# The split of the next expert's w1 in quarters of its columns, between the parts of the first product

### Which function is being tuned?

```python
N, D, E, F = (3072, 384, 8, 1024)
for e in range(E):                       # first layer
    mask = e_idx == e                    # argmax of x @ w_gate + modality_bias[modality_id]
    h = np.maximum(x[mask] @ w1[e], 0.0)
    out[mask] = gate_w[mask, None] * (h @ w2[e])
...
for e in range(E):                       # second layer
    for k in range(2):
        mask = top2[:, k] == e
        h = np.maximum(x[mask] @ w1[e], 0.0)
        out[mask] += top2_w[mask, k, None] * (h @ w2[e])
```

### Which lines change?

`low_w1` and `split_w1` take a quarter q of the columns in all three blocks of rows (768 elements of a partition in place of 1536) and count the semaphores to 4 for an expert in place of 2. Each stands in its own branch on `change`: on ScalarE right behind `hidden_high(s, q)`, on DVE right behind `hidden_low(s, q)`. TensorE's part q waits for quarter q of its expert only. The very first w1 of the first layer, loaded in two pieces during the attention, keeps the halves under new names (`first_w1`, `first_low_w1`), which count by 2.

```diff
+        def w1_quarter(tile, at, q):
+            return tile[:, at:at + WSZ].rearrange("p (c f) -> p c f", c=CC)[:, :, q * F // 4:(q + 1) * F // 4]
...
-                    sp.wait_ge(s_w1lo[l], n * 2)
+                    sp.wait_ge(s_w1lo[l], n * 4)
...
+            def split_w1(l, n, q):
+
+                act.wait_ge(s_w1[l], loaded(l, n, 1))
+                act.activation(w1_quarter(weights, W1_HI, q), w1_quarter(w1_raw, 0, q), ACT.Copy).then_inc(s_w1hi[l], 1)
...
-                    for q in range(1, 4):
-                        hidden_high(s, q)
-                    with act.If(change > 0):
-                        act.wait_ge(s_h[l], s * 4 + 4)
-                        act.nop(nofuse=True)
-                        for a in range(2):
-                            split_w1(l, run + 1, a)
+                    for q in range(4):
+                        if q:
+                            hidden_high(s, q)
+                        with act.If(change > 0):
+                            split_w1(l, run + 1, q)
...
+            def low_w1(l, n, q):
+
+                dve.wait_ge(s_w1hi[l], n * 4 + q + 1)
+                dve.tensor_tensor(w1_quarter(weights, W1_LO, q), w1_quarter(w1_raw, 0, q),
+                                  w1_quarter(weights, W1_HI, q), ALU.subtract).then_inc(s_w1lo[l], 1)
...
                     hidden_low(s, 0)
-                    hidden_low(s, 1)
...
-                    hidden_low(s, 2)
-                    split_x(s + 1, 1 - u, 0)
-                    hidden_low(s, 3)
+                        for q in range(4):
+                            if q:
+                                hidden_low(s, q)
+                            if q == 3:
+                                split_x(s + 1, 1 - u, 0)
+                            with dve.If(change > 0):
+                                low_w1(l, run + 1, q)
...
                     if runs_from(l, s):
-                        with dve.If(change > 0):
-                            for a in range(2):
-                                low_w1(l, run + 1, a)
                         split_x(s + 1, 1 - u, 1)
...
-                    pe.wait_ge(s_w1lo[l], run * 2 + 2)
+                    pe.wait_ge(s_w1lo[l], 4 if l == 0 and isinstance(s, int) and s == 0 else run * 4 + q + 1)
```

More of the change, by code:

```diff
@@ L743, in attention_step @@
                 if late(b, c) in (6, 7):
-                    split_w1(0, 0, late(b, c) - 6)
+                    first_w1(late(b, c) - 6)
                 if late(b, c) in (8, 9):
@@ L761, in loaded, with first_w1 @@
                 return (n + 1) * 16 + (16 if l == 0 and not (isinstance(n, int) and a == 0) else 0)
-            def split_w1(l, n, a):
-                act.wait_ge(s_w1[l], loaded(l, n, a))
+            def first_w1(a):
+                act.wait_ge(s_w1[0], 16 * (a + 1))
                 act.activation(weights[:, W1_HI + a * HALF:W1_HI + (a + 1) * HALF], w1_raw[:, a * HALF:(a + 1) * HALF],
-                               ACT.Copy).then_inc(s_w1hi[l], 1)
+                               ACT.Copy).then_inc(s_w1hi[0], 2)
+            def split_w1(l, n, q):
+                act.wait_ge(s_w1[l], loaded(l, n, 1))
+                act.activation(w1_quarter(weights, W1_HI, q), w1_quarter(w1_raw, 0, q), ACT.Copy).then_inc(s_w1hi[l], 1)
             def split_w2(l, n, a):
@@ L846, in _ @@
                 if l == 1:
-                    for a in range(2):
-                        split_w1(1, 0, a)
+                    for q in range(4):
+                        split_w1(1, 0, q)
                     for a in (1, 0):
@@ L948, in attention_step @@
                 if n_late == 10:
-                    low_w1(0, 0, 0)
+                    first_low_w1(0)
                 bonus_values(b, c)
                 if n_late == 10:
-                    low_w1(0, 0, 1)
+                    first_low_w1(1)
                 dve.wait_ge(s_y, 2 + g + 1)
@@ L1076, in pick_index, with first_low_w1 @@
                                        each(index[:, part]), ALU.is_equal))
-            def low_w1(l, n, a):
+            def first_low_w1(a):
                 part = slice(a * HALF, (a + 1) * HALF)
-                dve.wait_ge(s_w1hi[l], n * 2 + a + 1)
+                dve.wait_ge(s_w1hi[0], 2 * a + 2)
                 dve.tensor_tensor(weights[:, W1_LO + a * HALF:W1_LO + (a + 1) * HALF], w1_raw[:, part],
                                   weights[:, W1_HI + a * HALF:W1_HI + (a + 1) * HALF], ALU.subtract)\
-                   .then_inc(s_w1lo[l], 1)
+                   .then_inc(s_w1lo[0], 2)
+            def low_w1(l, n, q):
+                dve.wait_ge(s_w1hi[l], n * 4 + q + 1)
+                dve.tensor_tensor(w1_quarter(weights, W1_LO, q), w1_quarter(w1_raw, 0, q),
+                                  w1_quarter(weights, W1_HI, q), ALU.subtract).then_inc(s_w1lo[l], 1)
             def low_w2(l, n):
@@ L1383, in _ @@
                 else:
-                    low_w1(1, 0, 0)
-                    low_w1(1, 0, 1)
+                    for q in range(4):
+                        low_w1(1, 0, q)
                     split_x(0, 0, 0)
@@ L1400, in slot_step @@
                         change, fresh = lookup(dve, w1_now[l], s, 1), lookup(dve, w2_now[l], s, 1)
-                    hidden_low(s, 2)
-                    split_x(s + 1, 1 - u, 0)
-                    hidden_low(s, 3)
+                        for q in range(4):
+                            if q:
[4 more added lines that the diff above has]
+                                low_w1(l, run + 1, q)
+                    else:
+                        hidden_low(s, 1)
+                        hidden_low(s, 2)
+                        split_x(s + 1, 1 - u, 0)
+                        hidden_low(s, 3)
                     if runs_from(l, s):
-                        with dve.If(change > 0):
-                            for a in range(2):
-                                low_w1(l, run + 1, a)
                         split_x(s + 1, 1 - u, 1)
```

### What does the profiler show before the change?

How to read it: one execution, slowest core, us unless ns; L and a number is a source line. 1 busy time by engine, 2 the same in 40 slices (tenths; PEclk the granted TensorE clock), 3 DMA queues, 4 the chain that set the end, 5 groups by cost and what they waited for, 6 DMA issues and landing times.

```text
span 1002.8 us, 22144 instructions
## 1 busy us (share of the span) xinstructions
PE 911.3 (91%) x7285; PEld 882.7 (88%) x7286; DVE 537.1 (54%) x950; ACT 225.2 (22%) x393; POOL 354.9 (35%) x364
## 2 busy tenths in 40 slices
PE   6999999999999999581499999999999999999994
PEld 5888888999999999580399899998998999999894
DVE  8888998884333343248653444434435454543531
ACT  2232333122110121142220222203213131311210
POOL 7333334234312232102733243433434434243232
PEclk9999998999999999795599999999999999999997
DMA  6676782138111111442163444434434444422232
GB/s 246 204 231 222 260 284 87 40 87 333 60 36 47 47 39 56 130 139 82 48 212 49 113 102 112 100 55 104 100 55 102 118 102 110 108 42 49 41 55 42
DMA packets 54350, 111.45 MB, mean 111 GB/s; under 512 B 8592, under 2 KB 35472, under 8 KB 54288
## 3 DMA queue, kind: packets, MB, share of 16 engines
q1 hardware_dynamic: 34656, 71.07, 21.5%
q0 software_dynamic: 15744, 34.70, 17.2%
q10 hardware_dynamic: 3888, 4.89, 1.3%
HBM read 84.84 MB, written 25.81 MB: 110 GB/s over the span
## 4 chain that ended last, share of the span: by engine, by line
PE 83%; DVE 11%; issue 3%; DMA 2%; POOL 1%; ACT 0%; DVEq 0%; POOLq 0%; ACTq 0%
PE ps L1633 22%; PE ps L1635 22%; PE ps L1634 22%; PE ps L1545 3%; PE ps L1509 2%; PE ps L1505 2%; PE ps L1451 2%; PE ps L1474 2%; PE ps L1536 1%; DVE weights L1082 1%; DVE grow L886 1%; PE ps L1559 1%; PE ps L1570 1%; DVE scores L901 1%; PE ps L1499 1%
## 5 line engine op out<-in xcount | busy, mean ns | idle before, releaser
L1633 PE MATMUL ps<-x_hi,weights 128*128 128x256 f32 x984 | 280.2, 285 | 12.2 <-DVE x_lo L1354 12.2
L1635 PE MATMUL ps<-x_hi,weights 128*128 128x256 f32 x984 | 279.2, 284 | 0.0
L1634 PE MATMUL ps<-x_lo,weights 128*128 128x256 f32 x984 | 279.1, 284 | 0.0
L817 ACT ACTIVATE hid_hi<-ps 128x512 fp32r<-128x512 f32 x164 | 98.2, 599 | 563.1 <-PE ps L1635 538.3
L1633 PE MATMUL ps<-weights,hid_hi 128*128 (+1 forms) x616 | 214.2, 348 | 1.3 <-issue 1.0
L1359 DVE SCALAR_TENSOR_TENSOR hid_lo<-ps,hid_hi 128x512 fp32r<-128x512 f32 x164 | 112.7, 688 | 184.8 <-ACT hid_hi L817 180.0
L1635 PE MATMUL ps<-weights,hid_lo 128*128 (+1 forms) x616 | 207.3, 337 | 0.0
L1634 PE MATMUL ps<-weights,hid_hi 128*128 (+1 forms) x616 | 207.2, 336 | 0.0
L1633 PEld LDWEIGHTS ps<-x_hi,weights 128*128 128x128 f32 x984 | 188.3, 191 | 14.3 <-DVE x_lo L1354 11.5
L1634 PEld LDWEIGHTS ps<-x_lo,weights 128*128 128x128 f32 x984 | 188.5, 192 | 0.0
L1635 PEld LDWEIGHTS ps<-x_hi,weights 128*128 128x128 f32 x984 | 188.2, 191 | 0.0
(11 more groups left out here) (278 smaller groups left out, 1075.4 us busy)
## 6 DMA issues: line engine op xcount, KB each, us to landing
stage<-in_moe_w_dram SPq DMA_DIRECT2D x18, 1536.0 KB, 7.3
kv_in<-in_kv_T_dram SPq DMA_DIRECT2D x24, 512.0 KB, 5.7
kv_in<-in_kv_T_dram SPq DMA_DIRECT2D x24, 448.0 KB, 3.6
w_in<-in_w_T_dram SPq DMA_DIRECT2D x24, 258.5 KB, 4.2
out_dram<-zeros SPq DMA_DIRECT2D x25, 192.0 KB
x_rows<-y_tok ACTq DMA_DIRECT2D x24, 192.0 KB, 4.7
stage<-moe_rows SPq DMA_DIRECT2D x6, 768.0 KB, 4.8
stage<-in_moe_w_dram SPq DMA_DIRECT2D x2, 768.0 KB, 7.3
```

Of the source, the lines that this page charges most:

```text
L817: act.activation(hid_hi[:, 2 * q:2 * q + 2, :], h_ps[q], ACT.Relu).then_inc(s_hhi[l], 1)
L1633: pe.matmul(out_ps, hi, by_hi, start=first, stop=False)
L1634: pe.matmul(out_ps, hi, by_lo, start=False, stop=False)
L1635: return pe.matmul(out_ps, lo, by_hi, start=False, stop=final)
```

### How long did it take before?

| | |
|---|---|
| time, median of 3 | 1006.91 us (1001.61 to 1007.15) |
| the profiled execution: time, span, granted clock | 1004.47 us, 1002.8 us, 0.954 |
| TensorE matmuls, busy | 911.3 us, 91% of the span |
| DVE | 537.1 us, 54% |
| ScalarE | 225.2 us, 22% |
| GpSimd | 354.9 us, 35% |
| chain that ended last, by engine | TensorE 83%, DVE 11%, issue 3%, DMA 2% |
| `hidden_high`, 4 in a slot | 164 times, mean 599 ns |
| `hidden_low`, 4 in a slot | 164 times, mean 688 ns |

### Did it help?

Change in run time: -0.86%.

The kernel after the change takes 997.24 us (median of 6 runs, 995.03 to 999.79); the kernel before took 1007.03 us beside it (6 runs, 1001.61 to 1009.06). The two medians are 9.8 us apart; the ratio estimated from the runs, which isn't that of the two medians, is 0.9914, 95% interval 0.9889 to 0.9938, that is 8.7 us less with 6.2 to 11.2. The spread shrank as well: 4.8 us between the shortest and the longest run, 7.5 before. The profiled execution took 997.05 us with a span of 995.3 us; before it was 1004.47 with 1002.8. So the two traces differ by 7.5 us.

A forecast was written before the change was run, and what follows sets the result against it. TensorE's waits for DVE's x_lo at changes of expert were taken to cap the gain at 8.2 + 1.7 = 9.9 us; 4 x 1.8 + 1.5 = 8.7 us off 1006.9 gave 998.2 us, range 992.5 to 1003.

The forecast's parts named there:

- The forecast of the total: Whole kernel: 8.7 us off 1006.9, likeliest 998.2 us; faster by over 1% at 0.27, within 1% at 0.68.
- The mechanism: At changes of expert: quarters 0 to 2 are split during the first product, shrinking DVE's 3.42 us to about 0.9.
- what a short slot gives back: Changes of expert where TensorE waits for x_lo: 1.8 us for each of four, 1.5 for the first layer's.
- DVE's chain ends about 2 us earlier: Behind quarter 3 at a change of expert: DVE's chain then ends about 2 us earlier.
- 0.9 us was estimated: DVE's split of one quarter of w1: some 0.9 us, estimated from 1751 ns for half of w1.
- TensorE is then nearly ready: At these changes of expert the chain ends near the point where TensorE is ready; 1.8 us taken for each of four.
- 0.5 us off DVE's chain: Some 0.5 us of the chain's gain goes into extra branches and the later hid_lo for the short second product.
- counted only the waits: TensorE's waits before x_lo, 8.2 us in the second layer and 1.7 in the first: 9.9 us can return at all.
- The way to the other side: Branches and strided quarters delay hid_lo 0.5 us in 39 later slots, 19.5 us, about 1018; slower by over 1%: 0.05.

### Why was the prediction right, and where two of its sizes were wrong?

**The main cause.** At five changes of expert the last slot has one row tile (a short slot from here on), its second product is short, and TensorE waited up to 2.1 us for DVE, which split the whole next w1 (3.42 us) before the second row tile of the next slot (its low part is `x_lo`). With three quarters of that work placed inside the first product, TensorE's waits for x_lo there fell from 8.2 us in four cases to none in the second layer and from 1.7 us to none in the first, and the kernel from 1007.03 to 997.24 us. It is the place that does it: with the quarters and all else of the change kept, but all four quarters behind the last part of the first product, the kernel took 1008.0 us (the kernel before beside it 1005.73) and waited 8.3 us for x_lo again.

**The forecast of the total held.** It said 998.2 us, 8.7 us less than before; the measured ratio of 0.9914 is 8.7 us less, and the medians are 9.8 apart. The mechanism was the forecast one, but that the size came so close is luck: one term was too large and another was left out, and the two nearly cancel.

**Too large: what a short slot gives back.** The forecast took 1.8 us for each of four and 1.5 for the first layer's, 8.7 in all. The traces show 1.12, 1.37, 1.36 and 1.04, and 1.11: 6.0 us. The estimate that DVE's chain ends about 2 us earlier held (2.1 us by x_lo at the last short slot), and a quarter of w1 took 950 ns on DVE where 0.9 us was estimated. The step that was mis-sized is the next one, that TensorE is then nearly ready and turns 1.8 us of it into time. First, DVE has no pause left behind the first quarter, so that the next rows' first tile and with it the second half of the short second product come 0.2 to 0.45 us later in the second layer and 0.3 in the first. The forecast took 0.5 us off DVE's chain for this and for the branches, but it delays TensorE's own work. DVE had idled just before: 2.15 us at the last short slot, until ScalarE's first quarter was there, which itself came 1.57 us late with no releaser in the profile. It is not a matter of order: with DVE's old order put back into the kernel after, the slots got shorter by 0.11 to 0.18 us only, as a wait of up to 0.4 us for the hidden values' low part replaced that of up to 0.6 us for the rows. Second, TensorE doesn't start the next slot at once when the operands are there: 0.56 to 1.04 us pass from the start of its last matmul to the next one, as against 0.17 behind a slot with two row tiles. The chain that ended last in the kernel after, start us, us:

```profile
925.12 0.04 issue
925.17 0.55 PE ps L1563 x3
...
927.80 0.18 PE ps L1653
927.98 0.58 issue
928.55 0.38 PE ps L1651
```

x_lo had ended at 927.41 and the quarter of w1 before it. Before the change this start-up lay under the longer wait. What it consists of isn't shown. In the code the short slot skips a branch there, and the two with the longer delay (1.04 and 0.91) are at the end of a turn of the loop and just ahead of another branch; none of this was tried.

**Left out: the clock.** The forecast counted only the waits. Behind two of the four short slots of the second layer the kernel before ran the next first product in 10.02 us at a granted clock of 0.83; the kernel after needs 8.5 us at 1.00 behind all of them, 2.9 us less in the traces, counted by slots. Four kernels kept a gap of 2.25 to 2.42 us between the starts of two matmuls there: the kernel before, the same with only the new order on DVE, and the kernel after with all four quarters of w1 behind the last part of the first product, on both engines or on DVE alone. In their traces this happened behind 9 of 16 short slots. It happened behind none of 15 with a gap of 1.15 us or less (the kernel after, the same with the old order on DVE, and with TensorE waiting for all four quarters). On average that is 9/16 x 4 x 1.5 = 3.4 us, and 6.0 + 3.4 = 9.4 us stand beside the measured 8.7 (6.2 to 11.2). With TensorE's gap filled by 16 unused matmuls and everything else as before, the clock stayed at 1.00 behind all four and the kernel took 1003.38 us beside 1005.97 (ratio 0.9981, 0.9955 to 1.0006). So the counts bear out that the gap brings on the lower clock, and the times alone don't. The granted clock of whole runs agrees: it was 0.953 or less in 36 of the 73 runs with a recorded clock of the four kernels with the gap, and in none of the 29 of the four without it. Runs with the same clock show what is left of the gain: at 0.961 or 0.962 the kernel before took 1000.5 to 1002.2 us (6 runs), the kernel after 995.0 (one run), with DVE's old order 994.7 and with the coarser wait 994.9 (one each), which is 5.5 to 7.4 us less beside the 6.0 of the short slots. The Trainium skill, page "TensorE: Matmul & The Clock Gate", section "What's actually happening", says that a gate grants either the full clock or half of it, by how busy TensorE has been; the matmuls' distances of 0.12 and 0.21 us agree with two such levels.

**The way to the other side** was that the branches in every slot and the quarters' strided columns delay TensorE by 0.5 us each time, to 1018 us. Slots with two row tiles that follow another such slot take 17.5 to 17.6 us before and after: the branches cost TensorE nothing there. The quarters do cost DVE a little more, 950 ns for one as against 1751 for a half, but four of them in a row took 3.56 us where two halves took 3.42.

**The finer wait of TensorE** looks like a part of the gain and isn't: with TensorE waiting for all four quarters the kernel took 996.49 us, and the kernel before 1005.97 beside it. DVE splits the rows behind the last quarter, so the rows are always the later of the two.

### What carries over to other kernels?

When a buffer must be refilled between two uses, refill it piece by piece behind the part that read it last, and put the pieces on the engine whose chain ends the wait: moving the pieces early on ScalarE alone gave nothing here (1007.87 us, the kernel before 1005.73 beside it). Price the gain by the slots where the wait shows, read how much of it is left when the engine is ready by itself, and look into the slot behind it: here a gap of TensorE cost clock in the work that followed in 9 of 16 cases, so closing it paid twice. An engine whose pauses are filled with moved work is later with the work that follows: DVE's first row tile came 0.9 us later here.

### What did the runs show that I had not expected?

Behind a gap of 2.25 to 2.42 us in TensorE's work its clock fell for a little over 3 us, 0.6 to 1.6 us after it had taken up work again, in 9 of 16 cases; behind 1.92 to 2.06 us in the first layer it did so in none of 5. The kernel after has such a place left: in the first product of its very first slot TensorE pauses (2.29 us between two starts, for a table that DVE makes), the clock falls behind it, and the slot took 21.38 us; where the same pause was 2.14 us, in the kernel after with the coarser wait, the slot took 19.75. A pause of 2.41 us there, in the kernel with all four quarters behind the last part of the first product, brought no fall (20.01 us), so the length of the pause alone doesn't decide. The loads of the next expert are not what decides: in that same kernel the clock fell behind the last short slot at 59 GB/s, and stayed up behind the third at 252 GB/s. The times' spread shrinks with it, from 1001.6 to 1009.1 us before to 995.0 to 999.8 after, which fits a loss that comes by chance from run to run.
